# Pacing the loads of the first chunks by TensorE's own steps in a linear-attention and mixture kernel

### What does this kernel compute?

```python
# 1: attention with a decaying state, B=4 H=8 S=768 D=48
for t in range(S):
    cur = np.einsum('bhd,bhe->bhde', u[None] * kt, vt)
    y[:, :, t] = np.einsum('bhd,bhde->bhe', rt, state + cur)
    state = w[None, :, :, None] * state + np.einsum('bhd,bhe->bhde', kt, vt)
# 2: soft mixture of 8 experts, x is (3072, 384), 4 slots for each expert
logits = x @ phi
d = softmax(logits, axis=0)                  # dispatch, over tokens
slot_out[e] = np.maximum((d.T @ x)[e] @ w1[e], 0.0) @ w2[e]   # 384 -> 1024 -> 384
x = softmax(logits, axis=1) @ slot_out       # combine
# 3: feed-forward, 384 -> 2048 -> 384
out = np.maximum(x @ w_in, 0.0) ** 2 @ w_out
```

### What was edited?

SyncE's program for the loads up to unit 11. Before, six whole units are issued as buffers allow, and w1 begins after the values of the seventh unit (n = 6). After, five loads follow the first two units at once; then for m = 0 to 7 the rows of unit m+3 wait for the scores of unit m+1, the keys of unit m+4 for the first half of the output of unit m, and the values of unit m+2 for the end of unit m. The first two pieces of w1 go out at m = 6 and 7. A list without waits of its own beyond those for buffers brings the order to where the loop of chunk 3 takes it up. `later(c, hp, a)` is the unit a places on.

```diff
-            for hp in range(HP):
-                load_rows(*later(0, hp, 2))
-                load_keys(*later(0, hp, 2))
-                load_vals(0, hp)
-            for hp in range(HP):
-                load_rows(*later(1, hp, 2))
-                load_keys(*later(1, hp, 2))
-                load_vals(1, hp)
-                if hp >= 2:
-                    load_w1(0, hp - 2)
-            with sp.Fori(2, CH - 1) as c:
+            load_rows(0, 2)
+            load_keys(0, 2)
+            load_vals(0, 0)
+            load_keys(0, 3)
+            load_vals(0, 1)
+            for m in range(2 * HP):
+                sp.wait_ge(score_mm, m + 2)
+                load_rows(*later(0, m, 3))
+                if m == 2 * HP - 1:
+                    load_w1(0, 1)
+                sp.wait_ge(y_front, LEAD + m)
+                load_keys(*later(0, m, 4))
+                if m == 2 * HP - 2:
+                    load_w1(0, 0)
+                sp.wait_ge(y_mm, m + 1)
+                load_vals(*later(0, m, 2))
+            load_w1(1, 0)
+            load_vals(2, 2)
+            load_rows(2, 3)
+            load_w1(1, 1)
+            load_keys(3, 0)
+            load_vals(2, 3)
+            load_rows(3, 0)
+            load_w1(2, 0)
+            load_keys(3, 1)
+            load_rows(3, 1)
+            load_w1(2, 1)
+            with sp.Fori(3, CH - 1) as c:
```

### What does the profiler show before the change?

How to read it: one execution, slowest core, us unless ns; L and a number is a source line. 1 busy time by engine, 2 the same in 40 slices (tenths; PEclk the granted TensorE clock), 3 DMA queues, 4 the chain that set the end, 5 groups by cost and what they waited for, 6 DMA issues and landing times.

```text
span 385.1 us, 13067 instructions
## 1 busy us (share of the span) xinstructions
PE 365.4 (95%) x5260; PEld 328.2 (85%) x5260; DVE 243.9 (63%) x445; ACT 204.2 (53%) x389; POOL 58.8 (15%) x81
## 2 busy tenths in 40 slices
PE   1697999999999999999999999999999999999996
PEld 1586888888887345799999999999999999999996
DVE  7644777776776632788765657655666575566662
ACT  3633656666643113786665555555655555565552
POOL 6633554554500400000000000000000000000000
PEclk9998999999999999999999999999999999999999
DMA  5825999999994999300020002000200020002002
GB/s 128 252 63 171 299 316 339 339 320 321 374 369 157 376 419 393 133 2 1 0 83 0 3 2 82 0 0 0 82 0 0 0 82 0 0 0 82 2 0 82
DMA packets 21781, 50.72 MB, mean 132 GB/s; under 512 B 3776, under 2 KB 14784, under 8 KB 21376
## 3 DMA queue, kind: packets, MB, share of 16 engines
q1 hardware_dynamic: 20928, 50.34, 38.2%
q10 hardware_dynamic: 832, 0.10, 0.2%
HBM read 45.71 MB, written 4.72 MB: 131 GB/s over the span
## 4 chain that ended last, share of the span: by engine, by line
PE 93%; DVE 2%; issue 2%; POOL 1%; SPq 1%; DMA 1%; DVEq 0%; POOLq 0%
PE out_ps L1268 50%; PE score_ps L993 6%; PE h_ps L1250 6%; PE turn_ps L984 3%; PE y_ps L1025 3%; PE inc_ps L1003 3%; PE y_ps L1020 3%; PE wide L1179 3%; PE wide L1204 3%; PE x_ps L1011 2%; PE inc_ps L1050 2%; PE out_ps L1287 2%; PE inc_ps L1056 1%; PE wide L1231 1%; DVE acc L829 1%
## 5 line engine op out<-in xcount | busy, mean ns | idle before, releaser
L1268 PE MATMUL out_ps<-w_lo,act_hi 128*128 128x384 f32 x372 | 125.0, 336 | 0.0
L1268 PE MATMUL out_ps<-w_hi,act_hi 128*128 128x384 f32 x372 | 124.6, 335 | 0.0
L1268 PE MATMUL out_ps<-w_hi,act_lo 128*128 128x384 f32 x372 | 124.3, 334 | 0.0
L952 DVE TENSOR_TENSOR act<-relu_h 128x512 f32<-128x512 f32 x96 | 66.4, 692 | 72.0 <-ACT relu_h L700 71.9
L700 ACT ACTIVATE relu_h<-h_ps 128x512 f32<-128x512 f32 x96 | 57.5, 599 | 87.4 <-PE h_ps L1250 87.4
L1268 PEld LDWEIGHTS out_ps<-w_lo,act_hi 128*128 128x128 f32 x372 | 69.8, 188 | 3.8
L1268 PEld LDWEIGHTS out_ps<-w_hi,act_lo 128*128 128x128 f32 x372 | 69.9, 188 | 0.0
L1268 PEld LDWEIGHTS out_ps<-w_hi,act_hi 128*128 128x128 f32 x372 | 69.8, 188 | 0.0
L957 DVE TENSOR_TENSOR act_lo<-act,act_hi 128x512 fp32r<-128x512 f32 x96 | 66.5, 692 | 4.6 <-ACT act_hi L703 1.0
L703 ACT ACTIVATE act_hi<-relu_h 128x512 fp32r<-128x512 f32 x96 | 60.7, 633 | 3.9
L1250 PE MATMUL h_ps<-mix_t,gin 128*128 (+1 forms) x96 | 37.2, 391 | 0.1
(11 more groups left out here) (180 smaller groups left out, 438.0 us busy)
## 6 DMA issues: line engine op xcount, KB each, us to landing
w_sb<-in_w SPq DMA_DIRECT2D x16, 768.0 KB, 6.1
w_room<-in_w SPq DMA_DIRECT2D x8, 768.0 KB, 8.6
rows_t<-in_rk_t SPq DMA_DIRECT2D x48, 96.0 KB, 4.6
vals<-in_rkv_n SPq DMA_DIRECT2D x24, 192.0 KB, 3.9
keys_in<-in_rkv_n SPq DMA_DIRECT2D x22, 192.0 KB, 4.8
out_dram<-y_sb SPq DMA_DIRECT2D x5, 768.0 KB, 3.6
w_early<-in_w SPq DMA_DIRECT2D x4, 768.0 KB, 8.3
w_w<-in_w SPq DMA_DIRECT2D x4, 768.0 KB, 7.2
```

Source lines behind the costliest of these rows:

```text
L952: nc.vector.tensor_tensor(act[f % 2][:, :], relu_h[f % 2][:, :], relu_h[f % 2][:, :], ALU.mult).then_inc(act_done, 1)
L1268: last = nc.tensor.matmul(out_ps[t][:, 0:DM], a[f % 4][:, tok], w[:, f], start=(f == 0 and i == 0), stop=(f == NF - 1 and i == 2))
```

### How fast was the old version?

| what | value |
|---|---|
| median of three runs | 386.52 us (384.71 to 387.98) |
| profiled execution, its time and its span | 386.8 us, 385.1 us |
| TensorE busy | 365.4 us, 95% of the span |
| VectorE, ScalarE, GpSimd busy | 63%, 53%, 15% |
| chain that ended last, by engine | PE 93%, DVE 2%, issue 2%, POOL 1%, SPq 1%, DMA 1% |
| values load, issue to landing, median | 3.9 us |
| w1 load, issue to landing, median | 6.1 us |

### What did the forecast say?

The prediction took TensorE, busy 95% of the span, as the bound. Halt 1.9 us plus clock 1.7 us gave a gain of 3.6 us, at most 382.9 us; counting on most of it, it predicted 383.4 us, range 381.0 to 387.2 us.

### Faster or slower?

Slower: a run takes 2.2% more time than it did.

The changed kernel takes 394.2 us (median of six runs, 390.94 to 397.75). The kernel before, run beside it, takes 385.28 us (six runs, 384.56 to 387.98). The ratio is 1.0224, 95% interval 1.0191 to 1.0258: slower by 2.2%. One of the six runs, at 397.75 us, counts as slow and is left out of the ratio.

A forecast was written before the change was run, and what follows sets the result against it.

The forecast's parts named there:

- the later w1: From 52 to 60 us, DMA share 1.05: loads go out about three units ahead, so starting w1 later costs nothing.
- The halt: TensorE's 1.88 us of "issue" from 29.69 us, first pass of the loop, instructions read as late behind loads: 1.9 us gain.
- The clock term: From 32 to 36 us, behind the halt, the granted clock is 0.57: about 1.7 us to gain if the halt goes.
- The rival named for the slower side: Ninth unit's values land late behind w1: about 2 us plus 1.7 us of clock, 390.2 us; slower by over 1%: 0.07.

### Why was the prediction wrong?

The forecast was 383.4 us, 3.1 us faster out of a possible 3.6 us; measured were 394.2 us, 2.2% slower than before.

**Main cause.** The change makes most loads of the third to twelfth unit (a unit is one chunk of one pair of heads) wait for a step of TensorE one to two units before their use, and so cuts their lead: the values of the ninth unit go out 4.4 us before TensorE takes them up, before the change 11.8 us. That is enough while the queue holds nothing else (between 30 and 48 us such loads land in 2.2 to 2.5 us, by the medians of rows, values and keys). From 48 us on, pieces of w1 of 768 KB stand ahead of the loads; the rows of the twelfth unit then came 8.8 us after their issue, GpSimd, ScalarE and TensorE waited in turn, and the step from chunk 2 to chunk 3 took 23.5 us instead of 16.5 us. With the three waits on TensorE's steps taken out and everything else of the change left in, the kernel took 385.9 us, 1.0042 times the kernel before (0.9996 to 1.0089), and that step 16.5 us. The Trainium skill, page "DMA: Bandwidth & Descriptors", section "Queues, rings and completion order", says that each DMA engine takes the descriptors of a ring in order; the trace agrees: the values issued behind the first piece of w1 landed after 4.3 us and those behind the second after 6.5 us, against 2.4 us without w1.

**The step that failed: "loads there go out about three units of some 4.3 us ahead; I price the later w1 at nothing".** Three units of lead were read from the kernel before and carried over to a kernel whose very change takes them away. This term was worth nothing in the sum; in the two profiles it measured 7.0 us from chunk 2 to chunk 3 alone, with 0.6 us before and 1.7 us behind. Where the lead was kept, the price of nothing was nearly right: the kernel before with w1 held back to 51.6 us took 386.5 us, 1.0053 times its time. Where it was not kept, an earlier w1 did not help: with the waits and one piece of w1 in each step from the second on, the kernel took 394.1 us, and its halts began sooner, though by 48 us it had moved 8.3 MB, nearly the 8.7 MB of the kernel before. With the waits and w1 in its old places it took 389.7 us. Of all these kernels only those with all the waits lost 1% or more, the two without any 0.4 and 0.5%; how much the waits cost depends on how w1 falls among the loads.

**The halt was expected to go; it stayed.** The forecast put 1.9 us on it, read as TensorE's instructions coming late behind the packets of a burst of loads. It was 1.88 us before and 1.61 us after, and between 1.3 and 1.6 us in all six other kernels, with and without the waits; it was 1.6 us both in the changed kernel and in the one that had a piece of w1 in flight at the time (DMA share 0.40 and 0.90 from 28 to 32 us). So more traffic did not lengthen it, and spreading the loads did not remove it. That instructions came late may still be right: each of the eight traces lists just one 8 KB instruction load on DMA queue q14 between 20 and 45 us, and in each it begins within 0.3 us of the halt's start. That TensorE waits for this load is not shown; no run changed it.

**The clock term of 1.7 us was read from one profile.** The fall to 0.57 behind the halt is real in the execution that was profiled, with a mean clock of 0.996 and a span of 385.1 us. But 29 further runs of the kernel before had a mean clock of 0.999 or 1.0 and spans of 381.9 to 384.1 us, so most runs had no such fall to save. Of the 2.1 us of advantage in the first chunk, seen in the two profiles, about 1.7 us by that estimate were thus no gain over the usual run.

**The rival named for the slower side had the right place and the wrong size.** It was that the values of the ninth unit, behind the first piece of w1, land late and halt TensorE for about 2 us. They did, by 0.93 us. But it was priced as one event. As the DMA engines were full from then on (a share of 0.97 to 1.05, 311 to 332 GB/s from 52 to 110 us), the lead had no room to come back while TensorE ran on (read from these rows, not tested by itself), and rows, keys and values of the units that followed were late too. The halts brought the clock down as well, to a mean of 0.74 from 60 to 70 us and 0.92 from 70 to 80 us, at most 2.6 + 0.8 = 3.4 us by these two rows, as TensorE stood idle for part of that time. That is not the main cause: the changed kernel with only the rows one unit further ahead kept a clock of 1.00 there and still took 392.1 us.

**What is left open.** With the waits kept for the first four steps alone the kernel took 387.8 us, 1.0082 times the kernel before, although its values had 10.4 us of lead again. GpSimd still waited for rows there (10.1 us between 36 and 80 us). Why the other 0.8% remain was not tried further.

### What carries over to other kernels?

A wait that paces a load sets its lead, and the lead must cover the time to land under the load of the queue at that time, not in the quiet stretch where the pacing looks harmless. Before pacing loads, ask what shares their queue next: a bulk transfer that is harmless behind three units of lead stops the same loads with one unit. And an engine that works in order turns one late load into a wait for something else, so moving one kind of load earlier only hands the wait to the next kind.

### What did the hardware show beyond that?

TensorE's clock does not fall after every halt: from 32 to 36 us it was 0.57 behind a halt of 1.88 us in the kernel before and 0.58 behind one of 1.61 us in the kernel before with w1 held back, and it stayed at 1.00 behind one of 1.61 us in the changed kernel.

The rate of the DMA engines is not fixed at the share of about 1.04: with w1 in lots of three they moved 392 GB/s from 60 to 70 us, against 311 GB/s in the changed kernel at the same share. The Trainium skill, page "DMA: Bandwidth & Descriptors", section "Specifications", gives about 358 GB/s from HBM for a core, as half of the 716 GB/s that two cores share. Here one core ran alone, and its 392 GB/s show that this half is no bound for it.
